# Experts' first product with the weights stationary and x's two halves moving side by side

**Profile.** The page is one execution under the profiler, slowest core; times in us unless marked ns, Lnnn a source line. Parts: engine busy times, 40 slices in busy tenths (PEclk is TensorE's granted clock), DMA queues, the critical chain, the costliest instruction groups (busy, mean ns, idle before and its releaser), DMA issues.

```text
span 839.1 us, 13702 instructions
## 1 busy us (share of the span) xinstructions
PE 791.8 (94%) x4674; PEld 677.9 (81%) x4675; DVE 518.0 (62%) x1093; ACT 416.0 (50%) x991; POOL 303.0 (36%) x235
## 2 busy tenths in 40 slices
PE   3789999999999999999999999939999999999995
PEld 3578888888888888888898899837888888888883
DVE  4856665567555765576557334366676767767752
ACT  5578876656765676567666554523113223123000
POOL 4358743324332433343323221624325053253100
PEclk9999999999999999999999999959999999999998
DMA  9851111112110211021101200419363635634110
GB/s 321 278 172 41 36 36 36 35 35 74 35 35 24 83 38 36 18 73 36 36 17 40 101 0 1 139 63 334 130 206 102 230 113 189 223 113 163 51 38 25
DMA packets 33460, 78.78 MB, mean 94 GB/s; under 512 B 3744, under 2 KB 4544, under 8 KB 33408
## 3 DMA queue, kind: packets, MB, share of 16 engines
q1 hardware_dynamic: 18064, 36.38, 13.6%
q10 hardware_dynamic: 12224, 31.46, 10.8%
q0 software_dynamic: 3120, 10.26, 3.1%
HBM read 65.71 MB, written 12.37 MB: 93 GB/s over the span
## 4 chain that ended last, share of the span: by engine, by line
PE 88%; ACT 4%; DVE 3%; issue 2%; DMA 1%; POOL 1%; SPq 0%; DVEq 0%; POOLq 0%; ACTq 0%
PE acc L403 23%; PE ps_h L388 23%; PE ps_h L513 14%; PE acc L532 14%; PE ps_s L354 3%; PE acc L521 2%; PE misc L372 2%; PE ps_s L365 2%; PE misc L421 2%; PE misc L502 1%; ACT ps_s L620 1%; PE misc L414 1%; ACT ps_h L620 1%; DMA mask_sb<-in_masks 1%; ACT u_sb L635 1%
## 5 line engine op out<-in xcount | busy, mean ns | idle before, releaser
L1045 POOL TENSOR_TENSOR g_lo<-u_sb,g_hi 128x384 fp32r<-128x384 f32 x96 | 97.0, 1010 | 293.9 <-DVE g_hi L784 293.7
L388 PE MATMUL ps_h<-xT_hi,w_hi 128*128 128x384 f32 x384 | 133.9, 349 | 1.3 <-DVE xT_lo L767 1.3
L388 PE MATMUL ps_h<-xT_lo,w_hi 128*128 128x384 f32 x384 | 130.2, 339 | 0.0
L388 PE MATMUL ps_h<-xT_hi,w_lo 128*128 128x384 f32 x384 | 130.1, 339 | 0.0
L631 ACT ACTIVATE u_sb<-u_sb 128x384 f32<-128x384 f32 x96 | 50.3, 524 | 155.4 <-DVE u_sb L773 155.4
L403 PE MATMUL acc<-w_hi,g_hi 128*128 128x512 f32 x288 | 119.7, 416 | 2.0 <-ACT rows L646 1.1
L403 PE MATMUL acc<-w_lo,g_hi 128*128 128x512 f32 x288 | 113.1, 393 | 0.0
L403 PE MATMUL acc<-w_hi,g_lo 128*128 128x512 f32 x288 | 112.8, 392 | 0.0
L773 DVE TENSOR_SCALAR u_sb<-ps_h 128x384 f32<-128x384 f32 x96 | 53.5, 557 | 93.3 <-PE ps_h L388 93.3
L1083 POOL TENSOR_TENSOR w_lo<-stage,w_hi 128x1024 f32 (+1 forms) x32 | 75.7, 2395 | 34.7 <-ACT w_hi L581 25.0
L581 ACT ACTIVATE w_hi<-stage 128x1024 f32 (+1 forms) x32 | 31.6, 1048 | 109.0 <-issue 91.1
(11 more groups left out here) (166 smaller groups left out, 1638.5 us busy)
## 6 DMA issues: line engine op xcount, KB each, us to landing
stage<-in_w ACTq DMA_DIRECT2D x32, 512.0 KB, 4.9
stage<-in_pack SPq DMA_DIRECT2D x44, 352.0 KB, 2.9
stage_w<-in_w ACTq DMA_DIRECT2D x28, 512.0 KB, 4.1
x_row<-dispatched_x SPq DMA_DIRECT2D x22, 258.0 KB
w_loaded<-in_w_in SPq DMA_DIRECT2D x8, 512.0 KB, 7.5
w_loaded<-in_w_out SPq DMA_DIRECT2D x8, 512.0 KB, 5.0
dispatched_x<-x2T SPq DMA_DIRECT2D x8, 258.0 KB, 5.4
stage_w<-in_w SPq DMA_DIRECT2D x4, 512.0 KB, 6.6
```

Of the source, the lines that this page charges most:

```text
L388: mm = pe.matmul(ps_h[f % 2][:, 0:CHUNK], w[:, o:o + P], x[:, c % 2, k, :], start=(k == 0 and w is w_hi and x is xT_hi), stop=(k == KD - 1 ...
L1045: nc.gpsimd.tensor_tensor(g_lo[:, n % RING, :], u_sb[:, n % RING, :], g_hi[:, n % RING, :].bitcast(F32), ALU.subtract).then_inc(g_lo_done, 1)
```

**Timings so far.**

- time, median of 3 runs: 842.98 us (841.63 to 845.3)
- span of the profiled execution: 839.1 us
- TensorE matmuls busy: 791.8 us (94%)
- TensorE weight loads busy: 677.9 us (81%), overlapping
- VectorE busy: 518.0 us (62%)
- ScalarE busy: 416.0 us (50%)
- GpSimd busy: 303.0 us (36%)
- chain that ended last: TensorE 88%; its line 513 (first product) 14%, line 532 (second product) 14%, line 521 (transposes of the hidden rows) 2%

**Computes.**

```python
def _moe2_ref(x, w_gate, w_output_gate, w1, w2):   # x 2304x512, w1 8x512x1024, w2 8x1024x512
    logits = x @ w_gate
    e_idx = np.argmax(logits, axis=1)
    ...
    for e in range(E):
        mask = e_idx == e
        ...
        h = np.maximum(x[mask] @ w1[e], 0.0)
        ye = h @ w2[e]
        out[mask] = gate_w[mask, None] * eom[mask, e, None] * ye
    return out.astype(np.float32)
```

**Patch.** The first product is turned round: the weights become the stationary operand and x, already transposed, the moving one, so that the product comes out with the hidden features on the partitions and needs no transposes. The high and the low half of x lie next to each other in one tile. For each block of 128 features and each quarter of the contraction there is one matmul of 256 columns (high weights with both halves) and one of 128 columns (low weights with the high half, added to the first 128 columns). The four PSUM banks hold two blocks each. VectorE copies the low columns of a bank to SBUF and adds the high columns to them, bank by bank; relu is applied while the sum is split into high and low part for the second product, from SBUF and no longer from PSUM. The first product waits for both halves of x, and for the hidden banks of the tile before to be read.

```diff
--- before.py
+++ after.py
@@ -138,8 +138,7 @@
         phase2 = ExitStack()
         stage_w2 = sb("stage_w2", [P, STAGES, PIECE], F32, phase2)
         x_row = sb("x_row", [P, ROW], F32, phase2)
-        xe_hi = sb("xe_hi", [P, D], F32R, phase2)
-        xe_lo = sb("xe_lo", [P, D], F32R, phase2)
+        xe = sb("xe", [P, KD, 2, P], F32R, phase2)
         he = sb("he", [P, FE], F32, phase2)
         heT_hi = sb("heT_hi", [P, FE], F32R, phase2)
         heT_lo = sb("heT_lo", [P, FE], F32R, phase2)
@@ -152,6 +151,7 @@
         ps_s = ctx.enter_context(nc.psum_tensor("ps_s", [P, 2, 512], F32))
         misc = ctx.enter_context(nc.psum_tensor("misc", [P, 512], F32))
         acc = [ctx.enter_context(nc.psum_tensor(f"acc{i}", [P, 512], F32)) for i in range(3)]
+        ps_e = [ps_h[0], ps_h[1], acc[1], acc[2]]
 
         first_in = sem("first_in")
         consts_in = sem("consts_in")
@@ -216,8 +216,8 @@
         xe_hi_done = sem("xe_hi_done")
         e1_done = sem("e1_done")
         e2_done = sem("e2_done")
-        relu_done = sem("relu_done")
-        th_done = sem("th_done")
+        hidden_read = sem("hidden_read")
+        low_copied = sem("low_copied")
         heT_ready = sem("heT_ready")
         heT_hi_done = sem("heT_hi_done")
         y_ready = sem("y_ready")
@@ -503,23 +503,18 @@
                 mm.then_inc(tx_done, 1)
 
             def first_product(t, parity):
-                pe.wait_ge(xe_hi_done, t + 1)
-                for half in range(2):
-                    for x, w in ((xe_hi, w_hi), (xe_hi, w_lo), (xe_lo, w_hi)):
-                        if half == 0 and x is xe_lo:
-                            pe.wait_ge(xe_ready, t + 2)
-                        for k in range(KD):
-                            o = parity * SET * PIECE + k * PIECE + half * 512
-                            mm = pe.matmul(ps_h[half][:, :], x[:, k * P:(k + 1) * P], w[:, o:o + 512],
-                                           start=(k == 0 and x is xe_hi and w is w_hi),
-                                           stop=(k == KD - 1 and x is xe_lo))
-                mm.then_inc(e1_done, 1)
-
-            def transpose_hidden(t):
-                pe.wait_ge(relu_done, t + 1)
-                for k in range(FE // P):
-                    mm = pe.transpose(acc[1 + k // 4][:, (k % 4) * P:(k % 4 + 1) * P], he[:, k * P:(k + 1) * P], ident[:, :])
-                mm.then_inc(th_done, 1)
+                pe.wait_ge(xe_ready, t + 2)
+                pe.wait_ge(hidden_read, t + 1)
+                for f in range(FE // P):
+                    at = f % 2 * 2 * P
+                    for k in range(KD):
+                        o = parity * SET * PIECE + k * PIECE + f * P
+                        pe.matmul(ps_e[f // 2][:, at:at + 2 * P], w_hi[:, o:o + P], xe[:, k, :, :],
+                                  start=(k == 0), stop=False, skip_group_check=True)
+                        mm = pe.matmul(ps_e[f // 2][:, at:at + P], w_lo[:, o:o + P], xe[:, k, 0, :],
+                                       start=False, stop=(k == KD - 1), skip_group_check=True)
+                    if f % 2 == 1:
+                        mm.then_inc(e1_done, 1)
 
             def second_product(t, e, parity):
                 pe.wait_ge(w2_lo, KD * e + KD)
@@ -538,14 +533,12 @@
                 first_product(t + 1, nxt)
                 transpose_x(t + 2)
                 second_product(t, e, own)
-                transpose_hidden(t + 1)
 
             pe.wait_ge(counts_read, 1)
             transpose_x(0)
             pe.wait_ge(w1_lo, KD)
             first_product(0, 0)
             transpose_x(1)
-            transpose_hidden(0)
             pe.wait_ge(table_ready, 1)
             def expert(e, own, last):
                 tiles = pe.value_load(table[0:1, bass.ds(e, 1)], min_val=1, max_val=N // P)
@@ -711,7 +704,7 @@
 
             def expert_weights(e, more):
                 base = act.value_load(table[0:1, bass.ds(e + NE - 1, 1)], min_val=1, max_val=N // P + NE)
-                act.wait_ge(e1_done, base)
+                act.wait_ge(e1_done, base * 4)
                 w1_hi(e)
                 act.wait_ge(e2_done, base)
                 w2_hi(e)
@@ -954,26 +947,34 @@
 
             def x_tile(t, slot):
 
+                turned = misc[:, :].rearrange("p (k n) -> p k n", k=KD)
                 dve.wait_ge(tx_done, t + 1)
-                nc.vector.tensor_copy(xe_hi[:, :], misc[:, :]).then_inc(xe_hi_done, 1)
+                nc.vector.tensor_copy(xe[:, :, 0, :], turned).then_inc(xe_hi_done, 1)
                 nc.vector.tensor_copy(meta[:, slot, :], x_row[:, SC:ID + 1])
                 dve.wait_ge(xe_hi_done, t + 1)
-                nc.vector.tensor_tensor(xe_lo[:, :], misc[:, :], xe_hi[:, :].bitcast(F32), ALU.subtract).then_inc(xe_ready, 1)
-
-            def relu(t):
-                dve.wait_ge(e1_done, t + 1)
-                for half in range(2):
-                    ins = nc.vector.tensor_scalar(he[:, half * 512:(half + 1) * 512], ps_h[half][:, :], 0.0, None, ALU.max)
-                ins.then_inc(relu_done, 1)
+                nc.vector.tensor_tensor(xe[:, :, 1, :], turned, xe[:, :, 0, :].bitcast(F32), ALU.subtract).then_inc(xe_ready, 1)
+
+            def join_hidden(t):
+                dve.wait_ge(heT_ready, 2 * t + 2)
+                for b in range(4):
+                    dve.wait_ge(e1_done, 4 * t + b + 1)
+                    low = he[:, b * 2 * P:(b + 1) * 2 * P].rearrange("p (f n) -> p f n", f=2)
+                    parts = ps_e[b][:, :].rearrange("p (f x n) -> p f x n", f=2, x=2)
+                    nc.vector.tensor_copy(low, parts[:, :, 1, :]).then_inc(low_copied, 1)
+                    dve.wait_ge(low_copied, 4 * t + b + 1)
+                    ins = nc.vector.tensor_tensor(low, parts[:, :, 0, :], low, ALU.add)
+                ins.then_inc(hidden_read, 1)
 
             def hidden_tile(t):
-                dve.wait_ge(th_done, t + 1)
+
+                dve.wait_ge(hidden_read, t + 2)
                 for half in range(2):
                     part = slice(half * 512, (half + 1) * 512)
-                    nc.vector.tensor_copy(heT_hi[:, part], acc[1 + half][:, :]).then_inc(heT_hi_done, 1)
+                    nc.vector.tensor_scalar(heT_hi[:, part], he[:, part], 0.0, None, ALU.max).then_inc(heT_hi_done, 1)
                     dve.wait_ge(heT_hi_done, 2 * t + half + 1)
-                    nc.vector.tensor_tensor(heT_lo[:, part], acc[1 + half][:, :], heT_hi[:, part].bitcast(F32), ALU.subtract
-                                            ).then_inc(heT_ready, 1)
+                    nc.vector.scalar_tensor_tensor(out=heT_lo[:, part], in0=he[:, part], scalar=0.0,
+                                                   in1=heT_hi[:, part].bitcast(F32), op0=ALU.max, op1=ALU.subtract
+                                                   ).then_inc(heT_ready, 1)
 
             def y_tile(t, last=False):
 
@@ -991,16 +992,17 @@
 
             nc.vector.sem_inc(y_ready, 1)
             nc.vector.sem_inc(heT_ready, 2)
+            nc.vector.sem_inc(hidden_read, 1)
             nc.vector.sem_inc(y_free, 1)
             nc.vector.sem_inc(xe_ready, 1)
             split_w2(0, range(KD))
             x_tile(0, 0)
-            relu(0)
+            join_hidden(0)
             x_tile(1, 1)
             hidden_tile(0)
 
             def beside(t):
-                relu(t + 1)
+                join_hidden(t + 1)
                 x_tile(t + 2, 2)
                 y_tile(t)
                 hidden_tile(t + 1)
@@ -1009,7 +1011,7 @@
                 tiles = dve.value_load(table[0:1, bass.ds(e, 1)], min_val=1, max_val=N // P)
                 base = dve.value_load(table[0:1, bass.ds(e + NE, 1)], min_val=0, max_val=N // P + NE)
 
-                relu(base + 1)
+                join_hidden(base + 1)
                 x_tile(base + 2, 2)
                 split_w2(e + 1, range(0, KD // 2))
                 y_tile(base)
```

**Estimate beforehand.** TensorE was taken to bound the expert rounds: 0.7 us more per tile, about 14 us over 21 tiles, less some starting waits of the transposes, nothing added for VectorE, gave a forecast of 852 us, range 829 to 862.

**Outcome.** The kernel now needs 2.7% more time.

The changed kernel takes 865.13 us (median; 864.62 to 866.86) against 842.62 us for the kernel before in the same comparison: a ratio of 1.0269, 95% interval 1.0248 to 1.029. It is slower, by 22.5 us, and above the upper end of the range that was forecast (862). The two profiled spans differ by 24.1 us.

A forecast was written before the change was run, and what follows sets the result against it.

The forecast's parts named there:

- the pace: Expert rounds: TensorE is never idle for long and sets the pace, so its time per tile counts; 6.4 us before.
- the waits: Starting waits of the transposes: some go away with the change; no size given.
- narrow matmuls are paced by their loads: First product: a 128-column weight load, about 0.105 us, hides under 256 columns, not 128; a pair takes 0.22 us.
- The term per tile: TensorE's first product: 32 pairs take 7.1 us against 6.4 before, 0.7 us more per tile, about 14 over 21 tiles.
- VectorE was priced at nothing: Hidden banks: relu reads go, eight 256-column operations come, roughly 1.7 us more per tile; idle time covers it, nothing added.
- a warning for the first round of each expert: First round of each expert: VectorE's time is tight with the weight split beside it; no size given.

**Why the prediction was wrong: the pace was right, the waits had the wrong sign.**

The main cause of the 22.5 us: the turned product needs 64 weight loads per tile, and a matmul of 128 columns is shorter than a load. This makes about 17.4 of the 24.1 us between the profiled spans. A pair of one 256-column and one 128-column matmul starts every 0.228 us, where its 384 columns would take 0.177, so 32 pairs take 7.3 us; the 24 matmuls of 512 columns took 5.6. The eight transposes that went gave back 0.79 us. A round of the expert phase went from 12.50 to 13.28 us. With the old layout cut into matmuls of 128 columns, one costs 0.112 us, and the whole kernel 969.04 us (one run) against 842.35; cut into 256 columns it takes 842.84 us, as before. With 128 more columns in each matmul with the low weights, the changed kernel is only 5.4 us slower.

Point by point:

- That TensorE bounds the expert phase was right, before and after. With VectorE's operations on the hidden banks halved the kernel took 864.75 us against 865.13.
- That narrow matmuls are paced by their loads was right. It was read from two kinds of narrow matmuls in the first phase, 0.104 us each with 16 columns, and the forecast put a load at 0.105 and a pair at 0.22 us. The pair measured 0.228, and the load stream's step 0.11. Matmuls with 16 columns were a good witness, as their own columns take next to no time. By the Trainium skill, TensorE: Matmul & The Clock Gate, section LDWEIGHTS (loading the stationary operand), a load takes about its weight columns divided by 1.2 in ns; for 128 this gives an estimate of 107 ns. The trace is near it at a granted clock of 1.00, with 112 ns for each matmul of 128 columns in the old layout cut up, and not at 0.50, where they start every 213 ns.
- The term per tile was a little small. It was 0.7 us over 21 tiles, about 14 us. Measured it is 0.78 in 18 rounds, 14.0 us. The first three products add 3.4 more at the same steady prices, of which the first has no transposes of the hidden rows to set against it (1.7, 0.9 and 0.8 us): 17.4 us.
- The step that failed was the one on the waits. The sum was 843 + 14 = 857 us, and 852 was forecast, with a remark that some starting waits of the transposes go away. No row carried those 5 us, and nothing was set against them for the new wait: the first product now begins only when both halves of x are there. The runs showed the opposite sign, about 5 us lost at the start of the phase in place of 5 gained. In the trace before, TensorE waited there 0.9 us for x's high half, 0.9 us for the hidden rows and 1.1 us ahead of the product behind them; in the changed kernel it waits 1.6 us ahead of the first product and 2.8 us ahead of the second.
- Most of the 5 us is the clock. From its start to the transposes of x behind it the first product takes 9.8 us, 2.6 over the steady 7.2, for the clock is at one half for longer; before, it lost 1.3 us in the same way (6.8 against 5.5). The second takes 10.0 us, 2.8 over the steady pace, at a clock granted at 0.50 between 575 and 580 us, after TensorE had waited for VectorE; in the kernel before the clock in that window is 1.00, and this product lost nothing. Together the clock costs some 4.0 us more, and the later starts of the two products 0.9. With the wait ahead of the second product filled by 12 matmuls of 512 columns whose result nothing reads, the clock stayed at 1.00 and the interval between the transposes of x there fell from 13.43 to 10.44 us. The part of the first product was not tried in a run.
- VectorE was priced at nothing, with a warning for the first round of each expert, and its added work was put at 1.7 us per tile, where it measured 2.1. At two of those places TensorE was held up, for 2.0 us in all: a small miss. The warning named the weight split beside it; what lies in the chain that ended last is two small copies of 2.2 and 2.3 us (1.8 and 2.3 the second time) beside GpSimd's subtractions, in place of 0.17 each, and some 2 us of loop and register instructions. With VectorE's work on the hidden banks halved both waits were gone.

17.4 in the pace of TensorE, 5 at the start, 2.0 for VectorE and -0.4 behind the last transposes of x are, with rounding, the 24.1 us between the spans.

**What to carry to other kernels.**

Count weight loads before columns: in a stream where every matmul has new weights, each cost here the longer of its columns and its load, 0.112 us for 128 columns against 0.117 for 256. Turning a product round to spare transposes did not pay, as the moving side became narrow: the eight transposes gave 0.79 us back, and the 32 matmuls too narrow to cover a load took 1.7. And a forecast's last step should not take off what no row shows: where a first instruction gets more to wait for, the start of the phase has to be priced, with the clock that follows the wait.

**What the runs showed of the hardware.**

- Narrow matmuls with a load each went with a clock that stayed low. In the old layout cut into 128 columns TensorE's records fill every window from 590 to 605 us, and the granted clock is 0.50 in all of them; in the kernel before, whose first product has 512 columns, the clock is 0.99 in the window from 565 to 570 us, some 3 us after that product began. With 128 columns sixteen matmuls start every 3.41 us at the clock of 0.50 and every 1.79 us at 1.00, so a load with its matmul costs about twice as much at the lower clock. The first two intervals between transposes of x were 22.5 and 24.4 us, and 17.61 once the clock was up. In the changed kernel the window from 565 to 570 us has 0.68.
- A wait of the same length was not always followed by a lower clock. Ahead of its last second product TensorE waited 2.5 us in the changed kernel and with VectorE's work halved; the granted clock from 850 to 852 us was 1.00 in the first and 0.59 in the second, and the product took 5.9 and 7.4 us.
- In the changed kernel VectorE's copies of 128x2 numbers took 0.4 to 2.3 us where GpSimd was subtracting 128x1024 blocks, and 0.16 to 0.17 us otherwise. That is about 4 us of the chain at both places in which VectorE came last in the steady rounds. Which resource they share was not tried.
- The rounding of the hidden values (heT_hi, 512 columns, one tensor read) took 0.43 us from SBUF when undisturbed, 528 ns on the mean, against 686 from PSUM before, although the relu is now in it. The subtraction with two tensors (heT_lo) did not get cheaper: 744 ns on the mean against 692, with the relu in it too.
